# Attention with cluster masks and two expert layers on one core: a new prologue, x stored in tiles, and a masked product moved behind the fourth scores

**Trace summary.** How to read it: one execution, slowest core, us unless ns; L and a number is a source line. 1 busy time by engine, 2 the same in 40 slices (tenths; PEclk the granted TensorE clock), 3 DMA queues, 4 the chain that set the end, 5 groups by cost and what they waited for, 6 DMA issues and landing times.

```text
span 870.6 us, 13204 instructions
## 1 busy us (share of the span) xinstructions
PE 823.5 (95%) x5441; PEld 748.6 (86%) x5441; DVE 424.3 (49%) x690; ACT 288.9 (33%) x496; POOL 131.7 (15%) x125
## 2 busy tenths in 40 slices
PE   5799999999999999849999999999999999999996
PEld 4589998999989989749999999978888888888885
DVE  5746676776656763258555555544313111131111
ACT  3123323333323343445555555533213111121111
POOL 6001121211111210023333331000001000010001
PEclk9999999999979999859999999999999999999998
DMA  5212222222241101286767677640001000010001
GB/s 135 55 41 60 60 54 70 61 52 60 59 162 41 34 5 56 78 260 188 221 210 216 216 217 216 196 140 7 0 1 49 1 0 1 1 49 0 1 1 48
DMA packets 57471, 72.36 MB, mean 83 GB/s; under 512 B 17696, under 2 KB 40064, under 8 KB 57280
## 3 DMA queue, kind: packets, MB, share of 16 engines
q1 hardware_dynamic: 54624, 63.89, 24.9%
q0 software_dynamic: 2784, 7.58, 2.9%
HBM read 57.24 MB, written 6.30 MB: 73 GB/s over the span
## 4 chain that ended last, share of the span: by engine, by line
PE 90%; DVE 5%; DMA 2%; issue 2%; POOL 1%; ACT 0%; SPq 0%; POOLq 0%; ACTq 0%; DVEq 0%
PE bank L1287 14%; PE bank L1492 8%; PE bank L1494 8%; PE bank L1493 7%; PE pair L1245 5%; PE pair L1451 3%; PE pair L1453 3%; PE pair L1452 3%; PE first_pair L1271 3%; PE bank L1222 3%; PE first_pair L1273 3%; PE bank L1218 2%; PE first_pair L1512 2%; PE first_pair L1510 2%; PE first_pair L1511 2%; PE bank L1512 2%
## 5 line engine op out<-in xcount | busy, mean ns | idle before, releaser
L1287 PE MATMUL bank<-v_sb,prob 128*128 128x66 f32 x1152 | 145.7, 278 | 0.0
L1287 PEld LDWEIGHTS bank<-v_sb,prob 128*128 128x128 f32 x1152 | 144.6, 198 | 0.1
L891 DVE TENSOR_REDUCE neg_max<-pair 128x1 f32<-128x768 f32 x93 | 88.7, 954 | 73.6 <-PE pair L1245 73.5
L1177 DVE TENSOR_TENSOR g_sb<-bank,a_sb 128x512 f32<-128x512 f32 x36 | 24.9, 692 | 187.3 <-PE bank L1494 187.3
L1492 PE MATMUL bank<-x_hi,wt 128*128 128x512 f32 x288 | 112.1, 389 | 1.6 <-DVE x_lo L1158 1.6
L1494 PE MATMUL bank<-x_hi,wt 128*128 128x512 f32 x288 | 112.0, 389 | 0.0
L1493 PE MATMUL bank<-x_lo,wt 128*128 128x512 f32 x288 | 112.0, 389 | 0.0
L651 ACT ACTIVATE prob<-first_pair 128x384 f32<-128x384 f32 x128 | 59.6, 489 | 137.2 <-PE first_pair L1273 136.3
L958 DVE TENSOR_TENSOR wt<-w_raw,wt 128x2048 fp32r<-128x2048 f32 x41 | 93.6, 2287 | 15.7 <-ACT wt L686 15.7
L686 ACT ACTIVATE wt<-w_raw 128x2048 fp32r<-128x2048 f32 x41 | 78.3, 1909 | 1.7 <-DMA w_raw<-in_moe_w_dram 1.1
L1451 PE MATMUL pair<-ht_hi,wt 128*128 128x240 f32 x256 | 71.3, 279 | 0.0
(11 more groups left out here) (229 smaller groups left out, 1625.1 us busy)
## 6 DMA issues: line engine op xcount, KB each, us to landing
w_raw<-in_moe_w_dram SPq DMA_DIRECT2D x32, 1024.0 KB, 9.0
q_raw<-in_q_dram SPq DMA_DIRECT2D x16, 192.0 KB, 2.4
k_raw<-in_k_dram SPq DMA_DIRECT2D x16, 192.0 KB, 2.5
v_sb<-in_v_dram SPq DMA_DIRECT2D x16, 192.0 KB, 3.0
qb<-qa SPq DMA_DIRECT2D x16, 192.0 KB, 2.6
kc<-kd SPq DMA_DIRECT2D x16, 192.0 KB, 2.6
w_raw<-in_moe_w_a_dram SPq DMA_DIRECT2D x3, 1024.0 KB, 7.1
w_raw<-in_moe_w_b_dram SPq DMA_DIRECT2D x3, 1024.0 KB, 8.7
```

The source lines that it names most:

```text
L891: dve.tensor_reduce(neg_max[n % 2][:, t:t + 1], masked_in(n, t)[:, :, 0:HALF], AX.XY, ALU.max, negate=True).then_inc(mx_done, 1)
L1287: last = pe.matmul(o_tiles[:, t, :], prob[s][:, j, t * P:(t + 1) * P], v_in_sb[u][:, j, :], start=(j == 0 and t == 0), stop=(j == NT - 1), ...
```

**Timings so far.**

| | us |
|---|---|
| median of 3 runs | 874.21 (868.36 to 904.11) |
| the profiled execution | 872.69 |
| its span | 870.6 |
| PE busy | 823.5 (95%) |
| DVE busy | 424.3 (49%) |
| ACT busy | 288.9 (33%) |
| POOL busy | 131.7 (15%) |

**Computes.**

```python
q_assign = argmax(q_n @ c_n.T); k_assign = argmax(k_n @ c_n.T)      # 16 centroids per head
mask = q_assign[:, :, :, None] == k_assign[:, :, None, :]
scores = np.where(mask, scale * q @ k.T, -1e9)
attn = exp(scores - max) / sum
x = (attn @ v) as rows of 512                                      # 1536 tokens
e = argmax(xn @ en.T / tau); x = gate * (relu(x @ w1[e]) @ w2[e])   # 8 experts, 512 -> 1024 -> 512
out = ((x @ w_a) * (x @ w_b)) @ w_out                              # 512 -> 1536 -> 512
```

**Change tried.**

- **Setup transfers.** Centroids, constants, embeddings and tau are issued by ACT, each with a semaphore of its own. PE waits for the constants alone. ACT does a square root ahead of the centroids' and an exponential after the embeddings' (so both activation tables are loaded there).
- **Head 0 alone first.** DVE makes its low parts itself (`split_first`); its four units go through four banks (`first_banks`), ACT and DVE copy a half each (`first_unit`); the centroids are turned into `t1` between them. The expert embeddings move: DVE `experts_out` to round 1, PE `experts_turned` ahead of round 2, DVE `experts_in` to round 2, together with two casts of `late`.
- **Rows.** The products use rows 0 to 79 (masked) and 0 to 80 (scores) instead of 0 to 95 and 0 to 96; the row of maxima and ones is row 80. POOL's clearing is gone; SP writes the ones by four DMAs from `ones_r`.
- **The order up to round 1** is written out anew on PE, DVE and SP, with three calls `keep_busy(6)`, `keep_busy(2)`, `keep_busy(2)` on PE: ten products of 128x512 whose result is not used. Masked products of head 1 all run in round 0.
- **Steady rounds.** `masked_scores(r+2, 0)` is issued after `scores_t(r, 3)` instead of before it.
- **x.** The first batch is stored in six tiles (256 KB), one in each of rounds 9 to 14; the first weight chunk is loaded in round 13.

```diff
         @block.scalar
         def _(act):
-            act.wait_ge(setup_in, 64)
+            act.dma_start(cent[:], centroids.rearrange("h c d -> (h c) d")).then_inc(cent_in, 16)
+            act.dma_start(cst[:, 0:C_LATE], consts[:, 0:C_LATE]).then_inc(cst_in, 16)
+            act.dma_start(emb[:], expert_emb).then_inc(emb_in, 16)
+            act.dma_start(nrm[:, 8:9], tau.to_broadcast([P, 1])).then_inc(emb_in, 16)
+            act.wait_ge(setup_first, 1)
+            act.activation(nrm[:, 12:13], nrm[:, 13:14], ACT.Sqrt)
+            act.wait_ge(cent_in, 16)
...
+            act.activation(nrm[:, 14:15], nrm[:, 13:14], ACT.Exp)
...
-                if r == H + 1:
+                if H + 1 <= r <= H + NT:
                     sp.wait_ge(x_done, H)
-                    store_rows(0, 0, DM)
+                    store_tile(r - H - 1)
+                if r == HEADS - 3:
                     load_expert(0, 0, 0, (0,))
...
         @block.tensor
         def _(pe):
-            pe.wait_ge(setup_in, 64)
+            pe.wait_ge(cst_in, 16)
...
+            def keep_busy(times):
+                for _ in range(times):
+                    pe.matmul(bank[2][:, :], qa[0][:, 0:P], qa[0][:, 0:512], start=True, stop=True)
...
+            first_unit(0)
+            first_unit(1)
+            centroids_turned()
+            first_unit(2)
+            first_unit(3)
+            unit0(0, 4)
+            for unit in range(4):
+                unit0(1, unit)
+            unit0(0, 5)
+            unit0(0, 6)
+            unit0(1, 4)
+            masked_scores(0, 0)
+            masked_scores(0, 1)
+            for unit in range(4):
+                unit0(2, unit)
+                masked_scores(0, 2 + unit)
+            unit0(2, 4, 0)
+            unit1("max", 0)
+            unit0(2, 4, 1)
+            keep_busy(6)
+            unit0(1, 5)
+            keep_busy(2)
+            unit0(1, 6)
+            keep_busy(2)
+
+            scores_t(0, 0)
+            scores_t(0, 1)
+            times_v(0, 0)
+            masked_scores(1, 0)
...
+            for r in range(1, HEADS):
+                if r == 2: experts_turned()
                 scores_t(r, 0)
...
                 for n in made(r): unit0(n, 0)
+                scores_t(r, 3)
                 for n in masked(r): masked_scores(n, 0)
-                scores_t(r, 3)
                 for n in made(r): unit0(n, 1)
                 times_v(r, 2)
```

More of the change, by code:

```diff
@@ L381, in early_parts @@
             return KD if j < NT else KD - 1
-        rounds = range(-5, HEADS + 1)
+        rounds = range(-1, HEADS + 1)
         t1_index = {}
@@ L453, in _ @@
             load(0)
-            sp.dma_start(cst[:, 0:C_LATE], consts[:, 0:C_LATE]).then_inc(setup_in, 16)
             load(1)
[L456 to L460, removed]
+            sp.wait_ge(setup_first, 2)
+            for u in range(4):
+                sp.dma_start(kc[u][D + C:D + C + 1, :].rearrange("a (t q) -> a t q", t=NT).bitcast(F32),
+                             ones_r[:].bitcast(F32)).then_inc(ones_in, 16)
+            load(2)
+            load_v(0)
+            operands(0)
+            load_v(1)
+            operands(1)
+            hot_rows(0)
+            load(3)
+            load(4)
+            load_v(2)
+            operands(2)
+            row_max(0)
+            hot_rows(1)
+            for r in range(HEADS + 1):
                 for n in loaded(r):
@@ L560, in fill_lost @@
                 pool.tensor_tensor(xs, xs, v_fill[:], ALU.add).then_inc(x_done, 1)
-            for n in split(-4):
+            for n in range(1, 4):
                 low_parts(n)
[L564 to L576, removed]
+            for r in range(HEADS + 1):
                 if valid(r - 1):
@@ L986, in _ @@
-            for r in range(HEADS):
-                if r == 0: row_max(1, 2)
+            split_first()
+            centroids_out()
+            first_unit(1)
+            centroids_in()
+            first_unit(3)
+            high_parts(1)
+            dve.wait_ge(cst_in, 16)
+            dve.tensor_copy(ident_bf[:], ident)
+            dve.tensor_copy(upper_bf[:], cst[:, C_UP:C_UP + P])
+            link(dve.tensor_copy(desc_bf[:], cst[:, C_D16:C_D16 + C]))
+            high_parts(2)
+            logits_maxed(0)
@@ new lines, in _ @@
+            one_hot(0)
+            mask_rows(0)
+            find_keys(0)
+            for t in range(NT):
+                row_max(0, t)
+            logits_maxed(1)
+            one_hot(1)
+            mask_rows(1)
+            find_keys(1)
+            high_parts(3)
+            logits_maxed(2)
+            one_hot(2)
+            row_max(1, 0)
+            row_max(1, 1)
+            mask_rows(2)
+            row_max(1, 2)
+            row_max(1, 3)
+            find_keys(2)
+            sum_v(0)
@@ L1253, in unit1 @@
                 if kind == "max":
+                    if n == 3:
+                        pe.wait_ge(setup_dve, 4)
                     pe.wait_ge(mx_done, 6 * n + 6)
```

260 lines of the change are left out of this document (155 added, 105 removed).

**Estimate beforehand.** TensorE was taken as the bound, busy 95% of the span, losing time to waits and low clock. 872.7 - 13.2 - 6.7 - 1.2 + 0.5 = 852.1, or 853.6 us against medians; range 845 to 866.

**Outcome.** Change in run time: -1.4%.

The changed kernel takes 857.26 us (median of 5, 854.98 to 950.28) against 871.81 for the kernel before (5, 867.23 to 904.11): a ratio of 0.9858, interval 0.981 to 0.9905, so 1.4% faster. The forecast was faster by 20.6 us; the medians differ by 14.6. That ratio leaves out executions that lie well above the fastest of the same kernel, and here they are part of the finding: of the eleven executions measured of the changed kernel (with the first experiment), six took 854.7 to 857.6 and five took 868.3, 869.3, 916.9, 930.4 and 950.3. The profiled one is one of these five, at 868.25 with a span of 866.4.

What follows compares the result with a forecast made beforehand.

Steps and rivals of the forecast that it cites:

- Prologue to the first masked product and to head 0's scores: Before round 0: first masked product at 22.0 us instead of 27.93, head 0's scores at 37.8 instead of 44.16.
- The price of the unused products: Ten 128x512 products ahead of head 0's scores: 4.3 us without cover, 2.8 us counted on the path.
- the fewer rows: Masked products with 80 instead of 96 contraction rows: nothing taken; a possible 6.7 us kept out of the sum.
- Round 0: From head 0's to head 1's scores: 23.7 us, with masked products waiting for DVE's row maxima, 0.6 us lost four times.
- The other end of the forecast: Upper end for round 0: 39.5 us if all of it runs at 1.2 GHz.
- the prologue's term: Prologue and round 0 together: head 1's scores start at 61.5 instead of 74.73 us, 13.2 us less.
- rise of the clock at 67 us: Kernel before, profiled execution: PE at 1.2 GHz until about 67 us, so 22.94 us of round 0 at that level.
- Rounds 4 and 10: Waits for the hot rows' transfer go: 1.2 us less in round 4, 6.7 less in round 10.
- The 6.7 us of round 10: Storing x in tiles and loading the chunk in round 13 makes round 10 ordinary, 18.57 instead of 25.28 us.
- The order's cost per head: Steady rounds, masked product behind scores 3: no cost, margin 0.2 us; rival that 14 rounds pay 4.2 us, 858, chance 0.08.
- The tiles' stores: Rival in rounds 10 to 13: each tile's store costs 6.7 us as the big one did, 880 us, chance 0.04.
- The rival of the late clock: Round 0: the clock rises late despite the unused products; worst 869.4 us, half-way about 861, chance 0.18.

Runs made afterwards that it cites:

- the first experiment: The changed kernel measured again without any edit, six executions: ratio 0.9857 against the kernel before, times 854.7 to 930.4 us.
- the run with the store at once: Changed kernel with the first batch of x stored at once in round 9 and the first weight chunk behind it, as before: ratio 0.9864.
- the steady parts alone: Kernel before with x stored in tiles, the chunk in round 13 and the masked product behind scores 3, its prologue as it was: ratio 0.9927.
- The eleven products: Changed kernel with eleven more unused 128x512 products inside round 0 (four, six and one): four of six executions above 865 us, the profiled one 854.73 us.
- twelve wide products: Changed kernel with twelve instead of six unused products ahead of head 1's one-hot transposes: 873.6 to 967.5 us; with eleven more inside round 0, ratio 0.9885.
- the wide products alone: Kernel before with only ten unused 128x512 products added, four ahead of head 1's second masked product and six ahead of head 0's scores: ratio 0.9939.

**Why the prediction was right or wrong.**

**Direction and interval.** Right: 857.26 lies in 845 to 866, and the change is faster, by 1.4% and not 2.4%. The prediction gave 0.66 to more than 2% and 0.30 to what came. There is luck in it too: five of the eleven executions lie above the upper end of 866, two of them in the five that gave 857.26; the next six gave a median of 863.41.

**Prologue to the first masked product and to head 0's scores.** Right: 22.0 forecast and 22.52 measured, 37.8 and 37.98. Two errors inside it made up for each other: q and k landed at 4.50 instead of 3.69 (the new transfers beside them may be the reason, which no run shows), and the logits began at 9.97 instead of 9.2; on the other side, PE had fewer pauses among head 0's masked products, which start from 22.52 to 28.90 where 22.0 to 29.1 was forecast. The price of the unused products was mis-sized: 2.8 us on the path were forecast, and the run without them starts head 0's scores 4.3 us earlier, as much as ten times 0.43. That the fewer rows would bring nothing is confirmed: the next product starts 0.43 us after a masked pair of 80 rows (45.45 to 45.88 in the profile after) as after one of 96 (156.42 to 156.85).

**Round 0.** 23.7 us was forecast. With the clock up from start to end it takes 25.8 (the run with the store at once), and up to 26.4 in the profiles in which it rises shortly after the start. The mechanism, DVE's row maxima, was right, and so was the number of waits; their size was not: four times 0.6 us were forecast and 3.5 us in four places measured, and PE's own work was 22.2 us instead of 21.0. Head 1's scores start at 63.9 and not 61.5, so the term is 10.8 instead of 13.2. The other end of the forecast is confirmed to 0.1 us: 39.5 us all at 1.2 GHz, 39.6 in the run without the wide products.

**What that 10.8 was measured from.** The forecast difference missed by 6.0 us: 3.7 because the kernel after came to 857.26 and not 853.6, and 2.4 because the median of before is 871.81 over five executions and was 874.21 over three. Of the terms, the prologue's was too large for more than its own round 0. The single profile of before had its round 0 at 30.57 us, and the same prologue took 27.3 us in the profile of the steady parts alone; against that one the prologue's term is 71.2 - 63.9 = 7.3. The ratios say the same: 0.9858 over 0.9927 is 0.993, about 6 us for the prologue. The step that was off is the one that took the profiled execution's rise of the clock at 67 us for every execution's. Two profiles show two rises, at 67.1 and near 60; that most executions of before have the earlier one is argued from the ratios.

**Rounds 4 and 10.** 7.9 us forecast, 6.3 measured (interval 3.3 to 9.3) for the steady parts together. But with one of the two edits undone the ratio stays at 0.985 to 0.986, with waits of at most 1.24 us and the clock up in the profiles; the intervals, 5 us to either side, leave room for a loss of a few. The 6.7 us of round 10 appear only with both undone: a wait of 2.0 us, and a fall of the clock on top, in two profiles of two.

**The order's cost per head.** None, as forecast: round 4 of the changed kernel is 18.58 us with PE busy for 18.46, as the undisturbed round before was 18.57 with 18.46.

**The rivals.** The tiles' stores did not collide with anything. The rival of the late clock had the wrong event with the right object: in all eleven profiles with wide products the clock was up at the latest 4 us into round 0, and in three of them it then fell. The prediction had no term for that: its 23.7 us take a round 0 in which PE waits four times and keeps its clock. By the times it did so in six executions of eleven. Over all eleven the median is 857.6 and the mean 879.1 us, above the kernel before. Whoever runs this kernel once should expect some 855 us in about half the cases, and 868 to 950 in the rest.

**What stays open.** Shown is, in three profiles (868.25, 930.36 and 894.19 us), that the clock falls in round 0 within 2.2 us of a wait for a row maximum. That the wait is the cause is not shown: in two profiles of kernels with the same waits (854.22 and 856.1 us) the clock stayed up, and with shorter waits the long executions were no fewer. That all executions above 865 us have a fall in round 0 is argued only. Their mean granted clocks (0.965 to 0.851) don't decide it, because the record can begin at 1.00 while the products run at 1.2 GHz: 853.2 us stands beside 0.966 in one run and 868.3 us beside 0.963 in another. Nor are long executions a matter of the wide products or the new round 0 alone, as the steady parts alone and the run without wide products have them too. The eleven products separate one of six from six of six at twelve wide products, and do nothing visible at six (four of six against three). Over all kernels with unused products in round 0, 12 of 30 executions are above 865, over those with the new prologue and wide products but none in round 0, 22 of 35; a difference of that size can be chance. No profile is of such an execution of a kernel with filled waits, so whether the clock fell there or was late in rising is not known.

**What to carry to other kernels.**

Products that nobody reads, put in front of a stretch, can be worth more than a better order of the work: ten of them brought 5.3 us net in the old prologue, for 4.3 us of PE time, and the whole change without its wide products was no faster than the kernel before (1.0034). The two small edits alone, ten products (0.9939) and the steady parts (0.9927), would give 0.9866 if they add up, against 0.9858 for the whole change; they were not run together, and no run shows that the rest of the new prologue is worth anything. An early rise of the clock is worth what the rounds behind it keep of it: a fall in round 0 cost 14 us in one profiled execution and about 76 in another (930.4 against 854.2), and what brings it about stays open. Unused products in a wait cost no time where a profile shows them. Judge such a change by all its executions and not by one profile: the one after was 13 us from the better half of its kernel.

**What was unexpected of the hardware.**

The clock can return to 2.4 GHz very late: 34, 48 and 174 us after its fall in the three profiles that have one in round 0. In the execution of 930.36 us PE was busy for 135.80 us out of 135.80 in the steady rounds at 1.2 GHz, and the clock stayed there; the same rounds at 2.4 GHz kept the clock in every profile with waits of up to 1.24 us and lost it behind one of 2.0 us, in round 10 of the kernel before and of the run with the wide products alone. So the same rounds can go on for long at either speed, 18.6 or 33.8 us each. "Busy" in these rows means instructions in flight, and their ends are modelled. The Trainium skill ("TensorE: Matmul & The Clock Gate", Part 1) states that sustained activity releases the lower clock; if an instruction in flight is such activity, 174 us at the lower clock cannot be, and this trace disagrees. What in these rounds keeps the clock from coming back was not tried.
